# A convolution kernel's loads put in another order: pieces of x and v behind chunks of a table, three tables behind the network's input

**Profile.** One profiled execution on the slowest core, in us unless ns is written; L12 is line 12 of the kernel. 1 busy time (PEld: TensorE's weight loads), 2 busy tenths in 40 slices (PEclk: granted clock), 3 DMA queues, 4 the chain that ended last, 5 costly groups with the idle time before them and its releaser, 6 DMA issues.

```text
span 1409.5 us, 22600 instructions
## 1 busy us (share of the span) xinstructions
PE 1397.7 (99%) x8342; PEld 1385.3 (98%) x8342; DVE 852.0 (60%) x1100; ACT 1000.8 (71%) x1428; POOL 189.0 (13%) x157
## 2 busy tenths in 40 slices
PE   9998999999999999999999999999999999999999
PEld 9998999999999999999999999999999999999998
DVE  6744636746666666666666666666666666666664
ACT  7654345556777777777777777777777777777776
POOL 5577405540000000000000000000000000000000
PEclk9999999999999999999999999999999999999999
DMA  8544333560000000000000000000000000000000
GB/s 267 140 113 109 106 100 106 162 187 21 19 19 19 18 13 12 12 18 18 18 18 18 18 18 18 18 18 18 18 18 18 18 18 18 18 18 18 6 7 13
DMA packets 32645, 63.74 MB, mean 45 GB/s; under 512 B 3964, under 2 KB 24876, under 8 KB 32348
## 3 DMA queue, kind: packets, MB, share of 16 engines
q1 hardware_dynamic: 32064, 62.76, 15.2%
q10 hardware_dynamic: 540, 0.42, 0.1%
HBM read 50.38 MB, written 6.39 MB: 40 GB/s over the span
## 4 chain that ended last, share of the span: by engine, by line
PE 96%; DMA 1%; ACT 1%; POOL 1%; DVE 0%; issue 0%; SPq 0%; ACTq 0%
PE ps L1204 26%; PE ps L1206 26%; PE ps L1205 25%; PE ps L884 5%; PE ps L449 4%; PE ps L900 4%; PE ps L947 3%; PE ps L953 3%; PE ps L925 1%; DMA f_ring<-in_fwd 1%; ACT big L646 1%; POOL big L400 0%; DMA big<-in_pos_by_pair 0%; PE ps L872 0%; POOL big L594 0%
## 5 line engine op out<-in xcount | busy, mean ns | idle before, releaser
L1192 DVE TENSOR_TENSOR act_lo<-act_f,act_hi 128x832 fp32r<-128x832 f32 x480 | 487.0, 1025 | 120.9 <-ACT act_hi L1148 112.6
L1204 PE MATMUL ps<-act_hi,w_hi 128*128 128x416 f32 x960 | 338.4, 353 | 0.7 <-DVE act_lo L1192 0.7
L1204 PE MATMUL ps<-in_hi,w_hi 128*128 128x416 f32 x960 | 336.6, 351 | 0.0
L1205 PE MATMUL ps<-act_lo,w_hi 128*128 128x416 f32 x960 | 336.2, 350 | 0.0
L1206 PE MATMUL ps<-act_hi,w_lo 128*128 128x416 f32 x960 | 336.0, 350 | 0.0
L1206 PE MATMUL ps<-in_hi,w_lo 128*128 128x416 f32 x960 | 335.6, 350 | 0.0
L1205 PE MATMUL ps<-in_lo,w_hi 128*128 128x416 f32 x960 | 335.0, 349 | 0.0
L1190 DVE CAST act_hi<-act_f 128x832 fp32r<-128x832 f32 x240 | 143.3, 597 | 291.9 <-ACT act_f L1143 291.9
L1138 ACT ACTIVATE relu<-ps 128x832 f32<-128x832 f32 x240 | 207.8, 866 | 130.7 <-PE ps L1206 126.6
L1145 ACT ACTIVATE act_f<-ps 128x832 f32<-128x832 f32 x240 | 207.2, 863 | 102.0 <-PE ps L1206 101.9
L1143 ACT ACTIVATE act_f<-relu 128x832 f32<-128x832 f32 x240 | 216.1, 900 | 22.1 <-ACT relu L1138 0.4
(11 more groups left out here) (74 smaller groups left out, 1097.9 us busy)
## 6 DMA issues: line engine op xcount, KB each, us to landing
f_ring<-in_fwd SPq DMA_DIRECT2D x52, 240.0 KB, 2.6
big<-in_inv SPq DMA_DIRECT2D x27, 338.0 KB
big<-in_x_by_channel SPq DMA_DIRECT2D x16, 390.0 KB
big<-in_v_by_channel SPq DMA_DIRECT2D x16, 390.0 KB
x_tile<-in_x_by_tile SPq DMA_DIRECT2D x30, 208.0 KB, 2.7
xy_tile<-big SPq DMA_DIRECT2D x60, 104.0 KB, 2.5
out<-yT SPq DMA_DIRECT2D x30, 208.0 KB, 1.9
big<-in_pos_by_pair SPq DMA_DIRECT2D x15, 208.0 KB, 5.1
```

The source lines that it names most:

```text
L1192: nc.vector.tensor_tensor(lo[:, :, :], f[:, :, :], hi[:, :, :].bitcast(F32), ALU.subtract)\
L1204: nc.tensor.matmul(to, w_hi[w][:, cols], hi, start=first, stop=False)
L1205: nc.tensor.matmul(to, w_hi[w][:, cols], lo, start=False, stop=False)
```

**Timings so far.**

- median of three timed runs: 1415.91 us
- profiled execution: 1411.62 us, span 1409.5 us
- TensorE (PE) busy: 1397.7 us, 99%
- ScalarE (ACT) / VectorE (DVE) / GpSimd (POOL) busy: 1000.8 / 852.0 / 189.0 us
- DMA, mean of the span: 45 GB/s
- first 10 us: PE busy 8.34 us, DMA 284 GB/s
- from 60 to 80 us: PE busy 18.31 us, granted clock 1.00
- from 80 to 120 us: PE busy 40.00 us, POOL busy 36.13 us, granted clock 1.00
- from 120 to 130 us: PE busy 6.47 us, granted clock 0.86
- from 130 to 134 us: PE busy 4.00 us, granted clock 0.93

**Task.**

```python
# x, v: (1, 12480, 128); pos_emb: (12480, 64); w1: (64, 64); w2: (64, 128)
h_filt = (np.maximum(pos_emb @ w1, 0.0) @ w2) * np.exp(-0.01 * pos)[:, None]
Uf = np.fft.rfft(x * v, n=2 * S, axis=1)
Hf = np.fft.rfft(h_filt, n=2 * S, axis=0)
y = np.fft.irfft(Uf * Hf[None], n=2 * S, axis=1)[:, :S, :]
z = x * y
# two MLPs with d_ff 2048 behind it
z = np.square(np.maximum(z @ moe_w_in, 0)) @ moe_w_out
h = z @ moe2_w_in
out = (h / (1 + np.exp(-1.702 * h))) @ moe2_w_out
```

**Change tried.** Piece 0 of the second half's x and v is loaded behind the chunks 5 and 6 of the second transform's table (x behind 5, v behind 6) instead of ahead of chunk 4. Piece 5 is loaded behind the last chunk, 25, instead of ahead of chunk 22. GpSimd's work on the second half's pieces begins at group 5 instead of group 3. The loads of t1, t3 and the W2 table are issued by SyncE, behind the network's fifteen pieces and ahead of the first half's x and v, instead of by ScalarE at the start; W2's goes first.

```diff
--- before.py
+++ after.py
@@ -19,7 +19,8 @@
 PC = 8
 PIECES = HC // PC
 PIECES_AHEAD = 5
-U_FIRST = 3
+U_FIRST = 5
+FIRST_U_AT = 5, 6
 FG = 4
 NG = A // FG
 TB = 4
@@ -487,11 +488,11 @@
             sp.dma_start(pe_t[:, n * PB:(n + 1) * PB, :].rearrange("p j a -> p (j a)"), pe_pairs[:, cols])\
                 .then_inc(ld_pe[n], 16)
 
-        def load_u(h, i):
+        def load_u(h, i, both=(0, 1)):
 
             c = h * HC + i * PC
-            for to, rows in zip(x_and_v(h, i), (x_ch, v_ch)):
-                sp.dma_start(to, rows[:, c:c + PC, :]).then_inc(ld_u[i], 16)
+            for n in both:
+                sp.dma_start(x_and_v(h, i)[n], (x_ch, v_ch)[n][:, c:c + PC, :]).then_inc(ld_u[i], 16)
 
         def load_f(h, k):
 
@@ -519,6 +520,9 @@
 
         for n in range(NCH):
             load_pe(n)
+        sp.dma_start(big[0:128, W2_AT:W2_AT + 2 + D], out_net[:, 0:2 + D]).then_inc(w2_in, 16)
+        sp.dma_start(t1[:, :, :].rearrange("p k w -> p (k w)"), fwd1).then_inc(tables_in, 16)
+        sp.dma_start(t3[:, :], inv3).then_inc(tables_in, 16)
         for i in range(PIECES):
             load_u(0, i)
         for k in range(RING):
@@ -527,14 +531,13 @@
         for i in range(1, PIECES_AHEAD):
             load_u(1, i)
         stage_done(sp, "s1", 0)
-        load_u(1, 0)
         for k in range(RING, NG):
-            if k == NG - RING:
-                sp.wait_ge(u_folded, PIECES + 3 + 1)
-                load_u(1, 5)
             load_f(0, k)
-        sp.wait_ge(u_folded, PIECES + 4 + 1)
-        load_u(1, 6)
+            if k in FIRST_U_AT:
+                load_u(1, 0, (FIRST_U_AT.index(k),))
+        for i, consumed in ((5, 3), (6, 4)):
+            sp.wait_ge(u_folded, PIECES + consumed + 1)
+            load_u(1, i)
 
         p_made(sp, 0)
         stage_done(sp, "s2", 0)
@@ -662,9 +665,6 @@
         S3_HI_AT, FIRST_HI_AT = {4: (0, 0), 6: (0, 1), 9: (1, 0), 11: (1, 1)}, 7
         HI_AT = {0: (2, 0), 1: (2, 1), 5: (3, 0), 6: (3, 1)}
         act.dma_start(big[0:128, net_at:net_end], net).then_inc(net_in, 16)
-        act.dma_start(t1[:, :, :].rearrange("p k w -> p (k w)"), fwd1).then_inc(tables_in, 16)
-        act.dma_start(t3[:, :], inv3).then_inc(tables_in, 16)
-        act.dma_start(big[0:128, W2_AT:W2_AT + 2 + D], out_net[:, 0:2 + D]).then_inc(w2_in, 16)
         act.wait_ge(h_zero, 1)
         nc.scalar.activation(unread, H[:, 0, LOW:ODD], ACT.Relu)
         act.wait_ge(net_in, 16)
```

**After the run.** The edit saved 0.68% of the run time.

| | before | after |
|---|---|---|
| median of the timed runs | 1417.49 us (1415.41 to 2842.29, 4 runs) | 1404.31 us (1403.77 to 1404.77, 4 runs) |
| ratio to the kernel before, 95% interval | | 0.9932 (0.991 to 0.9954) |
| profiled execution, its span | 1411.62 us, 1409.5 us | 1403.92 us, 1401.8 us |

The median before counts one disturbed run of 2842.29 us, which the ratio leaves out. By the ratio the change is worth 9.6 us, with an interval from 6.5 to 12.8 us. The ratio, applied to the 1415.91 us from which the forecast was subtracted, gives 1406.3 us, just inside the range, and the 6.6 us lie at the lower end of the ratio's interval.

What follows compares the result with a forecast made beforehand. TensorE was taken to bound the kernel, busy in 1397.7 of 1409.5 us. Waits -5.2, slow matmuls -1.9 and GpSimd's later combination +0.5 summed to -6.6 us from 1415.91 us: 1409.3 us, range 1406 to 1415.

Steps and rivals of the forecast that it cites:

- The bound: Whole kernel: TensorE is busy in 1397.7 of 1409.5 us, so better feeding can win 12 us, 0.8%.
- The wait of 3.5 us goes: Second transform's table, chunk landing at 127.18 us: sending piece 5 behind the last chunk removes TensorE's longer wait, 3.5 us.
- The wait of 1.7 us at chunk 4 goes: Second transform's table: sending piece 0 in two parts behind later chunks removes TensorE's shorter wait, 1.7 us.
- The low clock behind the longer wait: Two groups of eight matmuls behind that wait, at granted clock 0.86, return to full speed: 1.17 + 0.69 = -1.9 us.
- The start of the kernel gives nothing: First 20 us: same bytes in another order, tables wanted only behind the network, which ScalarE paces; nothing counted.
- GpSimd's last combination comes 0.5 us later: Stage's end: GpSimd's last multiply falls five groups before it; TensorE already waits 0.8 us there: +0.5 us.
- Tables too late, or piece 0 too late for GpSimd, and the ring stalls: Slower case: tables land after the network, late piece 0 stalls the ring of spectra, several us each: about 1420 us.

Runs made afterwards that it cites:

- the second profile of the kernel before: The kernel before, unchanged, profiled once more: span 1416.6 us, the run took 1418.77 us; median of ten runs 1416.62 us.

**Why the prediction was right in its causes and too small in its size.**

The change made the kernel 9.6 us faster (ratio 0.9932, interval 0.991 to 0.9954), where 6.6 us were forecast; measured twice more beside the kernel before, it gave 9.5 us (7.1 to 12.0) and 12.0 us (9.8 to 14.3). It is faster mainly because it takes away two waits of TensorE for chunks of the second transform's table, and the slow matmuls behind each of them. In two profiles of the kernel before these two together cost 7.3 and 14.4 us; in the profiles of the changed kernel they cost nothing.

- **The bound (TensorE is busy 99% of the span, so 12 us at most are to be won): right for the profiled execution only.** TensorE at half its clock counts as busy: in the second profile of the kernel before it was busy throughout from 80 to 85 us at a granted clock of 0.56, with 28 matmuls where 48 are usual. That profile lost 6.3 us in slow matmuls alone, on top of 8.1 us of waits.
- **The wait of 3.5 us goes (SyncE was held for GpSimd and then sent piece 5, 780 KB of x and v, ahead of chunk 22): right, and both were needed.** With GpSimd started two groups earlier and the 780 KB left in place no wait was left there, and the kernel took 1407.6 instead of 1414.5 us; with SyncE held but the 780 KB moved none was left either, and it took 1410.3 us. With both put back into the changed kernel, where the hold ends later, TensorE waited 9.1 us and the kernel took 1415.8 us. With the move of piece 5 alone the kernel was 5.1 us faster, where the forecast had 3.5 + 1.9 = 5.4 us.
- **The wait of 1.7 us at chunk 4 goes (piece 0 was sent ahead of it): right, but this is the term that was sized wrong.** It was counted as 1.7 us with nothing behind it; the first profile had 0.26 us of slow matmuls there. Moving piece 0 alone gave 4.2 us (2.8 to 5.5). In the profiles of kernels that issue the same loads up to this chunk the wait was 1.7, 2.0, 2.7, 4.3 and 4.7 us, and none at all with only the tables moved, where the chunk landed 5.2 us after its issue; in the second profile of the kernel before it was 4.3 us, with 3.1 us of slow matmuls behind it. The cause is a backlog: five pieces of 780 KB at about 215 GB/s, behind which the chunk landed 6.89 us after its issue in one execution of the kernel before and 9.51 us in the other. With two of the five pieces moved elsewhere, and piece 0 still directly ahead of the chunk, the wait was gone.
- **The low clock behind the longer wait is worth 1.9 us: right in this profile, up to 3.3 us in others.** The first profile shows 1.87 us behind 3.5 us; at the same chunk, four others with waits of 3.7 to 4.0 us show 1.8, 3.2, 3.2 and 3.3 us.
- **The start of the kernel gives nothing: not refuted.** The first transform starts 0.7 us earlier in the profile of the changed kernel, and over fourteen profiles at 19.6 us in the mean with the tables behind the network's pieces against 20.3 us with them at the start. But with the tables alone moved it started at 20.15 us, beside 20.12 us in the kernel before, and by time this can't be told from nothing either (the changed kernel with the tables back at the start: 1405.0 against 1404.0 us, intervals that overlap).
- **GpSimd's last combination comes 0.5 us later: right.** The wait for it went from 0.8 to 1.2 us, and back to 0.8 us with GpSimd's start put back to group 3; the time didn't follow (1404.6 us so, 1404.0 us as changed).
- **Tables too late, or piece 0 too late for GpSimd, and the ring stalls (1420 us): nothing of it came.** Even with GpSimd's start left at group 3, no wait for piece 0 reached TensorE.
- **What made the forecast too small** is the point from which the sum starts: it took the losses of one profiled execution (1411.62 us, one of the kernel's faster ones) from the median of other, slower ones (1415.91 us). Taken from its own 1411.62 us, the same 6.6 us give 1405.0 us, which is 0.7 us from the measured 1404.3. By the second profile, what separates slower executions from that one is more of the very same waits and slow matmuls, and the change took that as well. That the profiled execution was 4.3 us below the median was the sign. The first four runs of the changed kernel lie within 1.0 us, and of its sixteen only one, at 1407.56 us, lies above 1405.1 us.

What stays open: why the same burst takes 2.6 us longer in one execution than in the other was not found (it moved 205 to 213 instead of 211 to 221 GB/s from 58 to 70 us, too little for it), and the extent of the slow matmuls behind a wait of nearly the same length (1.87 us behind 3.5, 3.29 us behind 4.0) was seen and not steered.

**What to carry to other kernels.**

When the profiled execution is faster than the median, the losses in its profile can be less than what the removal of a wait on a shared queue gives (here 7.3 us in one execution and 14.4 us in the other): subtract them from the profiled time, and look at how far the runs spread and at their granted clock before sizing the range. A load that must wait for a consumer should stand behind the loads that the bottleneck engine needs next, on a queue that is issued in order. A burst of prefetches lasts as long as its bytes take (here five times 780 KB, about 19 us at 215 GB/s), so its end has to be set against the next chunk that is needed. A wait of a fully loaded TensorE can cost nearly twice its length, since the matmuls behind it can run at half the clock for a while: here 1.8 to 3.3 us came behind waits of 2.0 to 4.7 us, and 0.26 us behind one of 1.7 us.

**What the runs showed of the hardware.**

- The granted clock fell to 0.50 while TensorE idled (125 to 130 us of the changed kernel with piece 5 put back ahead of chunk 22, a wait of 9.1 us), and eight matmuls then took 2.06 and 1.71 us instead of 0.89 and 0.88. Behind waits of 3.5 to 4.7 us the loss was between 1.8 and 3.3 us, behind 2.0 and 2.7 us it was 1.9 us each, and behind 1.7 us 0.26 us. The Trainium skill (TensorE: Matmul & The Clock Gate, What's actually happening) has a clock of two levels that follows how busy the engine has been; the trace agrees with both levels.
- With only x and v under way, transfers of 104 partitions, the DMA share stood at 0.82 to 0.85 and 211 to 217 GB/s (58 to 68 us of the kernel before), not at 1. By the Trainium skill (DMA: Bandwidth & Descriptors, Why a DMA increments its semaphore by 16 and not by 1) a transfer is spread over the largest number of engines up to 16 that divides its outer sizes, which for 104 is 13; 13 of 16 is 0.81, an estimate by that page, and the trace lies a little above it. No run here tried another number of partitions for x and v.
